# MLP1 in units of 2, 3, 4, 4, 4, 4 and 3 chunks, and two buffers for the carried state

### Which function is being tuned?

```python
def _attn_ref(q, k, v, a_re, a_im):
    mag = np.sqrt(a_re * a_re + a_im * a_im)
    scale = np.minimum(mag, 0.999) / (mag + 1e-06)
    a_re_n, a_im_n = (a_re * scale, a_im * scale)
    for t in range(S):
        ar, ai = (a_re_n[:, :, t, :, None], a_im_n[:, :, t, :, None])
        new_re = ar * S_re - ai * S_im
        new_im = ar * S_im + ai * S_re
        kv = np.einsum('bhd,bhe->bhde', k[:, :, t], v[:, :, t])
        S_re, S_im = (new_re + kv, new_im)
        y[:, :, t] = np.einsum('bhd,bhde->bhe', q[:, :, t], S_re)
    return y

x = y.transpose(0, 2, 1, 3).reshape(B * S, H * D)      # 3072 x 384
x = np.maximum(x @ w_in, 0.0) ** 2 @ w_out             # MLP1, hidden 2048
g = x @ w_gate                                         # MLP2, hidden 1536
out = (g / (1.0 + np.exp(-g)) * (x @ w_val)) @ w_out2
```

### What was edited?

MLP1's eight units of three chunks become seven of 2, 3, 4, 4, 4, 4 and 3 chunks. Each chunk takes eight pieces of the stream, with a pace of their own in chunks 3 to 5 (and none before), so that the first unit's works begin in chunk 3. The attention's steps on TensorE and ScalarE stand anew between the pieces; `inverse` and `signs` move by a piece on ScalarE, `denominator` goes behind the state on VectorE. `ghi` and `glo` have three slots in place of four and lie at up to 512 tokens; `stage_out` shares its memory with `y1s`. `St` has two buffers: the decayed state goes to the other one. The preparation of the last weight pieces moves one chunk ahead.

```diff
     NF1, NF2 = F1 // P, F2 // P
-    CPU = 3
-    UT = CPU * CH
-    NU = TOK // UT
     NC = TOK // CH
-    UPB = S // UT
+    UNITS = (2, 3, 4, 4, 4, 4, 3)
+    NU = len(UNITS)
+    LAST = [sum(UNITS[:u + 1]) for u in range(NU)]
+    UT = max(UNITS) * CH
+    tokens = lambda u: UNITS[u] * CH
+    first_token = lambda u: (LAST[u] - UNITS[u]) * CH
...
-        St = A("St", [KR, H, D])
+        St = A("St", [KR, 2, H, D])
...
-        stage_out = A("stage_out", [P, 4, DM])
...
+        stage_out = y1s[:, :, :].rearrange("p k t -> p (k t)")[:, 0:4 * DM].rearrange("p (j m) -> p j m", j=4)
...
-        GR = 4
-        ghi, glo = (sbuf(x_scope, n, [P, GR, UT], F32R) for n in ("ghi1", "glo1"))
+        GR, GR1 = 4, 3
+        ghi, glo = (sbuf(x_scope, n, [P, GR1, UT], F32R) for n in ("ghi1", "glo1"))
...
-        PLAIN, EARLY = 4, CPU
+        PLAIN, EARLY = 4, 3
...
-        LAG, SLOTS, TAIL = 2, 11, 7
+        LAG, TAIL = 2, 7
...
         h_bank = lambda u, j: 3 if u == NU - 1 and j % 2 else 4
+        slot_of = lambda u, j: (u * NF1 + j) % GR1
         def of_unit(u, ws):
-            return [w and (*w, u) for w in ws]
+            return [(*w, u) for w in ws]
...
             return old[0:5] + [new[0], old[5], new[1], old[6]]
-        STREAM = [None] * (CPU * SLOTS + 5) + of_unit(0, [WORKS[0], None, WORKS[1], None])
+        STREAM = of_unit(0, WORKS[0:2])
         for u in range(NU - 1):
-            STREAM += of_unit(u, WORKS[2:HEAD]) + [None] + border(u)
+            STREAM += of_unit(u, WORKS[2:HEAD]) + border(u)
         STREAM += of_unit(NU - 1, WORKS[2:])
-        AFTER = [w for w in STREAM[NC * SLOTS:] if w]
+        PACE = {1: (0,) * 8, 2: (0,) * 8, 3: (0, 0, 0, 0, 2, 2, 0, 0), 4: (1, 1, 1, 1, 1, 2, 1, 2),
+                5: (1, 1, 1, 1, 2, 2, 1, 2)}
+        SLOT, taken_works = {}, 0
+        for n in range(1, NC + 1):
+            for i, count in enumerate(PACE.get(n, (1,) * 8)):
+                SLOT[n, i] = STREAM[taken_works:taken_works + count]
+                taken_works += count
+        AFTER = STREAM[taken_works:]
+        assert all(SLOT[LAST[u + 1] + 1, 2] == [("up", NF1 - 1, u)] for u in range(NU - 2))
         def works_of(n, slots):
-            return [w for w in (STREAM[(n - 1) * SLOTS + i] for i in slots) if w]
+            return [w for i in slots for w in SLOT[n, i]]
+        def next_unit(n):
+            return LAST.index(n - 1) if n - 1 in LAST[1:-1] else 0
...
         @block.sync
                 sp.wait_ge(mlp1["xlo"], u)
-                sp.wait_ge(s_xst, 32 * CPU * (u + 1))
...
+                sp.wait_ge(s_xst, 32 * LAST[u])
...
             def weight1(i):
             weight1(2)
-            def unit(u, b_next, half, has_tail=True, has_head=True, has_next=True):
...
-            sp.wait_ge(s_wlo, KT3)
...
+            def chunk(n):
+                u = LAST.index(n - 1) if n - 1 in LAST else None
+                if u is not None:
+                    if u == 0:
+                        sp.wait_ge(s_wlo, KT3)
+                    mlp1_load(u)
+                if n + 2 <= NC:
+                    load_gates((n + 1) // CPB, (n + 1) % CPB, n + 2)
+                if n - 2 in LAST and n - 2 > LAST[0]:
+                    mlp1_store(LAST.index(n - 2) - 1)
+                if n + 2 <= NC:
+                    load_qk((n + 1) // CPB, (n + 1) % CPB, n + 2)
+                if n + 2 <= NC:
+                    carry_phase(n + 1)
+                store(n - 1, n)
+                if n + 2 <= NC:
+                    load_v((n + 1) // CPB, (n + 1) % CPB, n + 2)
+                if KT3 <= n + 2 < len(PIECES1):
+                    weight1(n + 2)
+            for n in range(1, NC + 1):
+                chunk(n)
...
         @block.gpsimd
...
+            def high_low(u, j):
+                i, g, t = u * NF1 + j, slot_of(u, j), tokens(u)
+                pool.wait_ge(mlp1["g"], i + 1)
+                pool.wait_ge(mlp1["out"], max(i + 1 - GR1, 0))
+                pool.tensor_copy(ghi[:, g, 0:t], rg[:, j % 2, 0:t]).then_inc(mlp1["hi"], 1)
+                pool.wait_ge(mlp1["hi"], i + 1)
+                pool.tensor_tensor(glo[:, g, 0:t], rg[:, j % 2, 0:t], ghi[:, g, 0:t].bitcast(F32), ALU.subtract)\
...
         @block.scalar
             def chunk(n):
                     high_gates(n + 1)
+                    inverse(n + 1)
...
                 if nxt:
-                    inverse(n + 1)
+                    signs(n + 1)
...
                 if nxt:
-                    signs(n + 1)
...
                 works(n, 2)
-                if n > CPU and n % CPU == 1:
-                    split_x(n // CPU - 1)
+                if next_unit(n):
+                    split_x(next_unit(n))
...
                     angle(n + 1)
-                works(n, 3, 4)
+                works(n, 3)
...
                 copy64(n)
-                works(n, 5, 6)
+                works(n, 4)
...
                     sines(n + 1)
-                works(n, 7)
+                works(n, 5)
...
                 copy32(n)
-                works(n, 8)
-                if KT3 <= n < len(PIECES1):
...
+                if n + 1 < len(PIECES1):
+                    weight1(n + 1)
+                works(n, 6)
...
                     log_size(n + 2)
-                works(n, 9)
-                if n + 2 <= NC:
                     magnitudes(n + 2)
-                works(n, 10)
+                works(n, 7)
...
             def early_chunk(n):
                 squares(n + 2)
+                if n == EARLY:
+                    split_x(0)
                 copy64(n)
-                if n == KT3:
...
+                if KT3 <= n + 1:
+                    weight1(n + 1)
+                works(n, 4)
                 sines(n + 1)
+                works(n, 5)
...
         @block.vector
             def decay_state(n):
                 dve.wait_ge(ev["DTev"], 2 * n)
-                dve.wait_ge(ev["pY"], n)
-                dve.tensor_tensor(St[:, :, :], St[:, :, :], bc(DT[:, NG - 1, :, 0:1], [KR, H, D]), ALU.mult)\
+                dve.wait_ge(ev["pY"], n - 1)
+                dve.wait_ge(ev["sadd"], passed(n - 1))
+                dve.tensor_tensor(St[:, n % 2, :, :], St[:, (n - 1) % 2, :, :],
+                                  bc(DT[:, NG - 1, :, 0:1], [KR, H, D]), ALU.mult)\
...
             def state(n):
                 if first(n):
...
+                    dve.wait_ge(ev["pY"], n - 1)
+                    dve.tensor_copy(St[:, n % 2, :, :], new).then_inc(ev["sadd"], 1)
...
                 dve.wait_ge(ev["sdec"], decayed(n))
-                dve.tensor_tensor(St[:, :, :], new, St[:, :, :], ALU.add).then_inc(ev["sadd"], 1)
+                dve.tensor_tensor(St[:, n % 2, :, :], new, St[:, n % 2, :, :], ALU.add).then_inc(ev["sadd"], 1)
...
             def chunk(n):
                     msq(n + 2)
-                if KT3 <= n < len(PIECES1):
...
+                if n + 1 < len(PIECES1):
+                    weight1(n + 1)
...
                     capped(n + 2)
-                    denominator(n + 2)
...
                     rotate_end(n + 1)
+                if n + 2 <= NC:
+                    denominator(n + 2)
...
             def early_chunk(n):
                 phases(n + 1)
+                if n == EARLY:
+                    split_x(0)
...
             def early_chunk(n):
                     weight1(2)
-                if n == KT3:
...
+                if KT3 <= n + 1:
+                    weight1(n + 1)
...
         @block.tensor
             def outputs(n):
                     if not first(n):
...
+                        ins = nc.tensor.matmul(dst, St[:, (n - 1) % 2, h, :], q_chunk[:, h, :, :], start=False, stop=True)
...
+                i, t = u * NF1 + j, tokens(u)
...
+                pe.wait_ge(mlp1["act"], i - (1 if u == NU - 1 and j else 0))
+                if u == 0 and j == 0:
+                    pe.wait_ge(ev["expG"], PLAIN)
...
-                h = banks[h_bank(u, j)][:, 0:UT]
+                h = banks[h_bank(u, j)][:, 0:t]
...
+                i, g, t = u * NF1 + j, slot_of(u, j), tokens(u)
+                pe.wait_ge(mlp1["lo"], i + 1)
+                if u == 0 and j == 0:
+                    pe.wait_ge(ev["expE"], PLAIN)
+                    pe.wait_ge(ev["expD"], PLAIN)
+                    pe.wait_ge(ev["thw"], PLAIN)
...
+                    c, dst = slice(m * P, (m + 1) * P), banks[5 + m][:, 0:t]
+                    nc.tensor.matmul(dst, wout_hi[:, j, c], ghi[:, g, 0:t], start=j == 0, stop=False,
...
             def chunk(n):
                     gate_sums(n + 1)
-                works(n, 2, 3)
+                works(n, 2)
...
                     block_sums(n + 1)
-                works(n, 4)
+                works(n, 3)
...
                 scores64(n)
-                works(n, 5)
+                works(n, 4)
...
                     phase_sums(n + 1)
-                works(n, 6, 7, 8, 9, 10)
+                works(n, 5, 6, 7)
...
             def early_chunk(n):
                 phase_sums(n + 1)
```

(75 more changed lines are left out.)

### What did one profiled run look like?

How to read it: one execution, slowest core, us unless ns; L and a number is a source line. 1 busy time by engine, 2 the same in 40 slices (tenths; PEclk the granted TensorE clock), 3 DMA queues, 4 the chain that set the end, 5 groups by cost and what they waited for, 6 DMA issues and landing times.

```text
span 1198.4 us, 23774 instructions
## 1 busy us (share of the span) xinstructions
PE 1124.7 (94%) x9576; PEld 1028.8 (86%) x9576; DVE 678.1 (57%) x992; ACT 651.0 (54%) x1250; POOL 243.7 (20%) x269
## 2 busy tenths in 40 slices
PE   3657999999999999999999999999999999999998
PEld 2546988989999989999989999898888888888887
DVE  6986878888887888887887311342222222222212
ACT  6776778778788778788786345422212222122211
POOL 2001333332333333343334344000000000000000
PEclk9877999999999999999999999999999999999999
DMA  3323222122122122122120132400000000000000
GB/s 128 109 67 100 68 67 68 54 50 84 42 71 63 42 61 60 41 60 61 55 70 28 32 125 73 132 27 27 27 1 27 27 27 27 1 27 1 28 1 27
DMA packets 42092, 62.49 MB, mean 52 GB/s; under 512 B 3840, under 2 KB 35456, under 8 KB 41600
## 3 DMA queue, kind: packets, MB, share of 16 engines
q1 hardware_dynamic: 41984, 60.97, 16.5%
HBM read 46.77 MB, written 14.16 MB: 51 GB/s over the span
## 4 chain that ended last, share of the span: by engine, by line
PE 75%; DVE 10%; ACT 6%; issue 5%; DMA 2%; SPq 0%; DVEq 0%; ACTq 0%
PE bank L1557 8%; PE bank L1558 8%; PE bank L1556 8%; PE bank L1461 4%; PE bank L1463 4%; PE bank L1580 4%; PE bank L1462 4%; PE bank L1576 4%; PE bank L1578 4%; PE bank L1477 4%; PE bank L1481 4%; PE bank L1479 4%; PE bank L1385 2%; PE bank L1367 2%; PE bank L1435 1%
## 5 line engine op out<-in xcount | busy, mean ns | idle before, releaser
L1262 DVE TENSOR_TENSOR prod<-bank,silu 128x512 f32<-128x512 f32 x72 | 49.8, 691 | 291.5 <-PE bank L1558 282.3
L886 ACT ACTIVATE silu<-bank 128x512 f32<-128x512 f32 x60 | 35.9, 598 | 269.6 <-PE bank L1558 269.6
L545 POOL CAST ghi<-rg 128x384 fp32r<-128x384 f32 x128 | 83.4, 652 | 459.3 <-ACT rg L739 459.3
L547 POOL TENSOR_TENSOR glo<-rg,ghi 128x384 fp32r<-128x384 f32 x128 | 151.2, 1181 | 10.2
L1461 PE MATMUL bank<-xhi,win_hi 128*128 128x384 f32 x384 | 132.4, 345 | 5.4 <-ACT rg L736 2.9
L1477 PE MATMUL bank<-ghi,wout_hi 128*128 128x384 f32 x384 | 130.5, 340 | 0.0
L1463 PE MATMUL bank<-xhi,win_lo 128*128 128x384 f32 x384 | 129.5, 337 | 0.0
L1462 PE MATMUL bank<-xlo,win_hi 128*128 128x384 f32 x384 | 129.2, 336 | 0.0
L1481 PE MATMUL bank<-ghi,wout_lo 128*128 128x384 f32 x384 | 128.9, 336 | 0.0
L1479 PE MATMUL bank<-glo,wout_hi 128*128 128x384 f32 x384 | 128.9, 336 | 0.0
L736 ACT ACTIVATE rg<-bank 128x384 f32<-128x384 f32 x128 | 62.3, 487 | 86.9 <-PE bank L1463 86.4
(11 more groups left out here) (158 smaller groups left out, 2669.4 us busy)
## 6 DMA issues: line engine op xcount, KB each, us to landing
gates_sb<-in_gates SPq DMA_DIRECT2D x48, 192.0 KB, 2.5
qk_sb<-in_qk SPq DMA_DIRECT2D x24, 384.0 KB, 3.1
v_sb<-in_v SPq DMA_DIRECT2D x24, 192.0 KB, 2.5
xT_scratch<-yT SPq DMA_DIRECT2D x48, 96.0 KB, 2.1
xin<-xT_scratch SPq DMA_DIRECT2D x8, 576.0 KB, 4.1
y1T_scratch<-y1s SPq DMA_DIRECT2D x8, 576.0 KB, 3.4
x<-y1T_scratch SPq DMA_DIRECT2D x6, 768.0 KB, 4.4
out<-o_sb SPq DMA_DIRECT2D x5, 768.0 KB, 4.1
```

What stands on the lines that cost most here:

```text
L547: pool.tensor_tensor(glo[:, j % GR, :], rg[:, j % 2, :], ghi[:, j % GR, :].bitcast(F32), ALU.subtract)\
```

### How long did it take before?

| | |
|---|---|
| median of 3 runs | 1200.56 us (1200.02 to 1200.76) |
| the profiled execution | 1200.15 us, span 1198.4 us |
| granted TensorE clock, mean | 0.981 |
| TensorE busy | 1124.7 us (94%), 9,576 products |
| VectorE busy | 678.1 us (57%) |
| ScalarE busy | 651.0 us (54%) |
| GpSimd busy | 243.7 us (20%) |
| chain that ended last | PE 75%, DVE 10%, ACT 6%, issue 5%, DMA 2% |

### What did the forecast say?

The prediction took TensorE to bound the kernel from 200 to 600 us, and chains of waits before 120 us. Its sum was 1200.6 - 5 - 12 - 2, about 1181 us, range 1171 to 1194.

### Did it help?

New time over old: 1.0039, so close to no change.

The changed kernel takes 1205.6 us (1203.9 to 1207.92) where the kernel before takes 1200.66 us, now the median of six executions: a ratio of 1.0039, 95% interval 1.0026 to 1.0053. It is slower by 5 us, and not faster by 20. The profiled execution took 1203.9 us, its span is 1201.8 us.

The account below looks back on a forecast made before the run.

Parts of the forecast that it names:

- TensorE bounds the chunks after the start: From 200 to 600 us TensorE is busy 389.61 of 400 us; only cheaper TensorE work or less idle time pays.
- Longer products: Sixteen chunks of MLP1: 1,152 products of 512 columns for 1,536 of 384 save 7 us; net -5 us.
- The start: Chunks 4 and 5 some 15 us shorter together, chunk 3 3 to 4 us longer; net -12 us.
- The second state buffer and coarser pieces: Steady part: the second buffer removes a wait, eight pieces leave less filler between dependent steps; -2 us together.
- The way to the other side: With eight pieces, VectorE's 22 us a chunk and waits show: 25 us over 19 chunks, about 1206 us; slower 0.07.

### Why was the prediction wrong?

(A chunk-work is one of MLP1's up or down works, nine products, over the tokens of one chunk: 0.52 us of TensorE, 768 in all.)

The main cause of the measured outcome is a shortage of MLP1 work for TensorE in chunks 6 to 10, made by the growing units. The works of a unit of two chunks have to last while three chunks come in, and those of a unit of three while four come in, so that chunks 7 to 9 hold 23 to 24 chunk-works in place of 30 to 33. TensorE needs about 23 us for such a chunk (10.1 us for the attention: chunk 7 of the kernel before took 27.9 us with 33 chunk-works and 0.6 us of idle time), but the chunks took 25.8 to 25.9 us. That is the length of the chain of dependent steps, which in chunk 8 spends 18 of its 26 us on ScalarE and VectorE, the issue of instructions included. Chunks 6 to 10 lost 13.0 us in that way, counted at equal work. With units of 2, 3, 3, 3, 3, 3, 3, 2 and 2 chunks, the works spread evenly over the chunks and all else of the change kept, the kernel took 1190.2 us against 1205.6 us, and chunks 6 to 10 got 14.9 us back. With units of three first and the step from three to four chunks moved to chunk 15 it took 1202.1 us, and chunks 15 to 18, with 96 chunk-works in place of 129, lost 10.5 us.

Point by point:

- **TensorE bounds the chunks after the start, so that only its work and its 10.4 us of idle time count.** True of the kernel before (389.61 of 400 us busy), and carried over to a kernel for which it no longer held. This is the step that failed: the prediction counted the chunk-works done by the end of chunk 5 (48 against 45; measured 50 against 45) and never how many the stream gives to the chunks behind it. In chunks 6 to 10 they fall from 159 to 115, and TensorE is idle for 15.6 us in place of 5.5 us.
- **Longer products, -5 us.** The products are cheaper, by nearly the size put down, but the time did not follow. A product of 384 columns in MLP1 starts 174 ns after the one ahead, one of 512 columns 228 ns (225 in MLP2, which the sum used), one of 256 columns 119 ns: 4.6 us less for sixteen chunks, 0.9 us more for the unit of two, -3.7 us net. Most of it came to nothing: in chunks 11 to 23, with 415 chunk-works in place of 417, TensorE was busy 4.0 us less and the stretch was 0.2 us shorter. Why is in part argued: the work of a chunk of units of four is 32 x 0.513 = 16.4 us and some 10.1 us of attention, 26.5 us, close to the 25.9 us of the chain above, and waits on ScalarE show (27.8 us in chunk 12, 26.9 in chunk 13, with 1.4 and 0.8 us of wait for `yT`).
- **The start, -12 us.** Right in kind, too large: -6.8 us. Chunks 4 and 5 took 50.4 us in place of 61.8 us, 11.4 us less and not 15. Chunk 3 took 29.6 us in place of 23.1 us, 6.5 us more and not 3 to 4, with 4.6 us of waiting for `xlo`: the trip of the first unit's input through DRAM is not hidden in chunk 3 either.
- **The second state buffer and coarser pieces, -2 us together.** With the second buffer alone added to the kernel before, the ratio was 0.9999 (0.9982 to 1.0017); TensorE waits there for the addition of the new state (7.5 us), not for the decay that the buffer frees. The pieces cannot be told apart from the sizes in the changed kernel alone, but with the same slots and steps, and only the works in them counted out for units of three, the kernel took 1190.2 us, and its chunks 6 to 20 took 411.5 us for 473 chunk-works where the kernel before took 418.4 us for 480, 3.3 us less for equal work. The order is no loss. Moving `yT` ahead of one activation on ScalarE in the changed kernel, with 15.2 us of waits for `yT` in it, gave 1205.2 us: the waits went over to the next copy.
- **The way to the other side** was put down to VectorE's 22 us a chunk and waits between eight pieces, at 1.3 us in each of 19 chunks, for a time of about 1206 us. That its figure meets the measured 1205.6 us is luck. The symptom was near (waits on the other engines show) and the cause was not: the new idle time is mostly where the work is short, about 2 us a chunk in chunks 6 to 10, and the eight pieces stayed in the kernel that took 1190.2 us.

The start's gain (6.8 us) and 3.6 us from chunk 24 on stand against the 13.0 us and another 0.8 us in chunks 11 to 23: +3.4 us in the spans.

That the chunks had room on TensorE was shown from both sides. With three more products in each of the second unit's works, 16.6 us of TensorE work, the kernel took 1210.0 us, 4.4 us more. With six of nine left out, 33 us of work, it took 1209.6 us, and was no faster at all, though there the granted clock fell to between 0.70 and 0.82, so that this run doesn't give the chunks' length at the full clock.

Left open: why a chunk in which a unit of four is split takes 29.5 us (chunks 14, 18 and 22). The traces show a wait for `rg` of 0.93 us there and a split of 1.5 us on ScalarE and 2.0 us on VectorE in the chain; no run isolates it. With units of three, the same 13 chunks (11 to 23) took 4.4 us less for equal work.

### What carries over to other kernels?

Where filler work from one stage hides the latency of another, count the filler that each step is given, not only the total: its rate is the size of the unit being worked off over the time that the next one takes to come in, and units that grow starve each step until the sizes are level again. The length of a step is the larger of the bound engine's work and the chain of dependent steps, so a step that is given less filler than that chain can hide gets shorter by less than the work that is gone (here the chunks stayed at 25.8 to 25.9 us with some 23 us of work). Filler that stands inside the chain lengthens it, too: here 4.8 us of it did.

An early, small first unit was worth having here (6.8 us); the units behind it should keep the size at which the filler just fills the step. Whether units that shrink towards the end pay, no run isolates.

### What did the runs show of the hardware?

- Taking work off TensorE made its remaining work slower. With two thirds of one unit's products left out, its granted clock fell from 1.00 to between 0.70 and 0.82 over three chunks, a mix of its two levels of 2.4 and 1.2 GHz. TensorE was busy for 20.2 of 28 us about chunk 8 there, with one wait of 3.9 us, and for 23.9 of 26 us in the changed kernel, with 1.0 us as its longest wait. In chunk 8 the groups of four of the attention's output products then start 0.43 us apart, and 0.22 us apart in the changed kernel at 1.00. From the timelines of TensorE, first with the products left out, then of the changed kernel:

```profile
225.90 0.68 PE L1457 MATMUL bank<-AT,v_sb 128*48 128x128 f32 x4 [1.30 <-DVE QN L1134]
226.32 0.68 PE L1460 MATMUL bank<-QN,St 96*48 96x128 f32 x4
226.75 0.68 PE L1457 MATMUL bank<-AT,v_sb 128*48 128x128 f32 x4
```

```profile
224.95 0.43 PE L1460 MATMUL bank<-QN,St 96*48 96x128 f32 x4
225.17 0.42 PE L1457 MATMUL bank<-AT,v_sb 128*48 128x128 f32 x4
```

  The Trainium skill, "TensorE: Matmul & The Clock Gate", Part 1, section "What's actually happening", says that the throttled state is the default and that activity releases it; the trace agrees, with 0.70 to 0.82 after the products were taken away and 1.00 with them.
- A product has a cost beside its columns. With 256, 384 and 512 columns the starts in MLP1 are 119, 174 and 228 ns apart at a granted clock of 1.00: twice the columns take 228 and not 238 ns, which leaves some 10 ns a product that do not go with the columns.

  The same page of the Trainium skill, section "Wait — 56ns, not 53.3ns?", has the columns divided by 2.4 GHz and about 2.5 ns more from start to start of warm products. By that estimate they would be 109, 163 and 216 ns. The traces here show 10 to 12 ns more than that, and for this kind of product (float32r, new weights for each) their number decides.
